# Value matmuls in rows of twelve, the misc bank's uses spread, a free signal raised earlier and one low part on GpSimd

## What was changed

The value matmuls of a group of three tiles are no longer issued in thirds (two matmuls, four records in the trace, per slot) but all six (twelve records) in one slot: 1, 3, 7 and 9 of a pair. ScalarE's copies of the outputs stand in the same slots. The table of misc uses is reordered: OHA comes at the end of slots 1 and 7, OHB early in slots 2 and 8 with a TURN at the end of the same slot, the other TURN in slots 4 and 10. In the last layer VectorE raises the signal for the free h_max and y buffers before the experts instead of behind its low parts; GpSimd computes the second half of the low part of ffn_w2, ahead of its store of the last expert tile; the numbers of the waits follow.

```diff
@@ -311,6 +311,7 @@
         s_fraw = [sem(f"ffn_raw_loaded{c}") for c in range(3)]
         s_fh = sem("ffn_high_parts_ready")
         s_fl = sem("ffn_low_parts_ready")
+        s_flp = sem("ffn_low_part_of_pool_ready")
         s_safe = sem("indices_outside_last_slot_ready")
         s_lhot = sem("last_slot_rows_marked")
         s_lsp = sem("last_slot_marks_in_psum")
@@ -375,16 +376,16 @@
                 return None if first else (TURN, n, 1, -1)
 
             return ((this_head(T1B), this_head(CL)),
+                    (None, this_head(OHA)),
+                    (this_head(OHB), turn_last(0)),
                     (None, None),
-                    (this_head(OHA), this_head(OHB)),
-                    (None, None),
-                    (turn_last(0), turn_last(1)),
+                    (turn_last(1), None),
                     (next_head(T1A), None),
                     (next_head(T1B), next_head(CL)),
+                    (None, next_head(OHA)),
+                    (next_head(OHB), turn(0)),
                     (None, None),
-                    (next_head(OHA), next_head(OHB)),
-                    (None, None),
-                    (turn(0), turn(1)),
+                    (turn(1), None),
                     (head_after(T1A), None))[i]
 
         def uses_in(slots, first, last):
@@ -412,6 +413,8 @@
         END = PROLOGUE + FIRST_USES + USES * (PAIRS - 2) + uses_in(SLOTS, False, True)
         LAST_TURN = tuple((1, 2 * PAIRS - 1, TURN, n, END + n) for n in range(2))
 
+        OUTPUTS_AT = {1: -1, HT: 0, QT + 1: 1, QT + HT: 2}
+
         def pair_at(u):
 
             return u // (H // 2), u % (H // 2)
@@ -437,7 +440,7 @@
 
         def marked_at(u, h):
 
-            return around(u, QT * (1 - h) + 2)[1][0][-1]
+            return around(u, QT * (1 - h) + 2)[0][0][-1]
 
 
         def xp_bank(half):
@@ -665,6 +668,10 @@
 
                     pool.wait_ge(s_safe, 1)
                     gather_results(0, moe_dram[0:ROWS - P, :], safe_at, lambda t, n: 2 * n + t)
+                    half = slice(KC * G // 2, KC * G)
+                    pool.wait_ge(s_fh, 4)
+                    pool.tensor_tensor(f_lo[1][:, half], f_raw[:, 1, half], f_hi[1][:, half].bitcast(F32),
+                                       ALU.subtract).then_inc(s_flp, 1)
                 pool.wait_ge(s_ya, k + 1 + 1)
                 pool.wait_ge(s_yd, k + 1 + 1)
                 first, count = slot_rows(k)
@@ -744,14 +751,6 @@
                                    k_lh[h][:, at], start=False, stop=True)
                 mm.then_inc(s_scores, 1)
 
-            def outputs(h, g, part):
-
-                for kt in range(2 * part, 2 * part + 2):
-                    half = kt % 2
-                    mm = pe.matmul(pv_bank[half * D:(half + 1) * D, 0:HALF], v_rows[h][:, kt, :],
-                                   probsT[:, g % 2, kt, :], start=(part == 0), stop=(part == 2))
-                return mm
-
             misc_use(FIRST_HEAD)
             head_ready(0, OHB)
             scores(0)
@@ -761,7 +760,6 @@
 
             def pair(u):
                 for i in range(SLOTS):
-                    g = i // HT
                     m1, m2 = around(u, i)
 
                     pe.wait_ge(s_probs, SLOTS * u + i + 1)
@@ -781,27 +779,26 @@
                             mm = pe.transpose(pt_bank[:, bank, kt * P:(kt + 1) * P],
                                               probs[:, i % 2, (bank * HT + kt) * P:(bank * HT + kt + 1) * P], ident)
                         mm.then_inc(s_ptp, 1)
-                    if g >= 1:
-                        half_outputs(u, g - 1, i % HT)
-                    elif not isinstance(u, int) or u:
-                        half_outputs(u - 1, 3, i % HT)
+                    if i in OUTPUTS_AT and (OUTPUTS_AT[i] >= 0 or not isinstance(u, int) or u):
+                        group = OUTPUTS_AT[i]
+                        half_outputs(*((u, group) if group >= 0 else (u - 1, 3)))
                     misc_use(m2)
 
-            def half_outputs(u, g, part):
-                if part == 0:
-
-                    pe.wait_ge(s_pta, SLOTS * u + HT * (g + 1) + 1)
-                    pe.wait_ge(s_ptd, SLOTS * u + HT * (g + 1) + 1)
-                    pe.wait_ge(s_vsp, 2 * u + g // 2 + 1)
-
-                    pe.wait_ge(s_outT, 4 * u + g + 1)
-                mm = outputs(g // 2, g, part)
-                if part == 2:
-                    mm.then_inc(s_pv, 1)
+            def half_outputs(u, g):
+
+                pe.wait_ge(s_pta, SLOTS * u + HT * (g + 1) + 1)
+                pe.wait_ge(s_ptd, SLOTS * u + HT * (g + 1) + 1)
+                pe.wait_ge(s_vsp, 2 * u + g // 2 + 1)
+
+                pe.wait_ge(s_outT, 4 * u + g + 1)
+                for kt in range(QT):
+                    half = kt % 2
+                    mm = pe.matmul(pv_bank[half * D:(half + 1) * D, 0:HALF], v_rows[g // 2][:, kt, :],
+                                   probsT[:, g % 2, kt, :], start=(kt < 2), stop=(kt >= QT - 2))
+                mm.then_inc(s_pv, 1)
 
             loop_pairs(pe, pair)
-            for part in range(3):
-                half_outputs(PAIRS - 1, 3, part)
+            half_outputs(PAIRS - 1, 3)
             misc_use(LAST_TURN)
 
 
@@ -955,7 +952,9 @@
                         if gc == 0:
 
                             pe.wait_ge(s_fh, 2 * i + 2)
-                            pe.wait_ge(s_fl, 2 * i + 2)
+                            pe.wait_ge(s_fl, (2, 3, 5)[i])
+                            if i == 1:
+                                pe.wait_ge(s_flp, 1)
                         wh = f_hi[i][:].rearrange("p (c n) -> p c n", c=KC)
                         wl = f_lo[i][:].rearrange("p (c n) -> p c n", c=KC)
                         for kc in range(KC):
@@ -966,7 +965,7 @@
                 if not last:
                     turn_combined(g + 1)
                 pe.wait_ge(s_fh, 8)
-                pe.wait_ge(s_fl, 8)
+                pe.wait_ge(s_fl, 7)
                 wh = f_hi[3][:].rearrange("p (c n) -> p c n", c=GC)
                 wl = f_lo[3][:].rearrange("p (c n) -> p c n", c=GC)
                 for t in range(2):
@@ -1061,11 +1060,9 @@
                             q_high(to, 2 * u + 2 - to, turned_at(u, to))
                         else:
                             k_high(to, 2 * u + 2 - to)
-                    if i % HT == HT - 1:
-                        if i >= HT:
-                            copy_outputs(u, i // HT - 1)
-                        elif not isinstance(u, int) or u:
-                            copy_outputs(u - 1, 3)
+                    if i in OUTPUTS_AT and (OUTPUTS_AT[i] >= 0 or not isinstance(u, int) or u):
+                        group = OUTPUTS_AT[i]
+                        copy_outputs(*((u, group) if group >= 0 else (u - 1, 3)))
 
             loop_pairs(act, pair)
             copy_outputs(PAIRS - 1, 3)
@@ -1456,6 +1453,8 @@
             dve.sem_inc(s_split_d, 8)
             dve.sem_inc(s_hl, 2)
             dve.sem_inc(s_yd, 1)
+            dve.sem_inc(s_fmx, 2)
+            dve.sem_inc(s_fyd, 1)
 
             def split_low(j, c):
                 dve.wait_ge(s_split_a, 8 * j + c + 1 + 8)
@@ -1520,9 +1519,9 @@
                                       hT_hi[:, 4 * half:4 * half + 4, 0:P].bitcast(F32),
                                       ALU.subtract).then_inc(s_hl, 1)
                 if last:
-                    for i in (0, 1):
-                        ffn_low(i, 0)
-                        ffn_low(i, 1)
+                    ffn_low(0, 0)
+                    ffn_low(0, 1)
+                    ffn_low(1, 0)
                 else:
                     rows_low(k + 1, after)
                     split_low(k + 1, 2)
@@ -1592,8 +1591,6 @@
             for i in (2, 3):
                 ffn_low(i, 0)
                 ffn_low(i, 1)
-            dve.sem_inc(s_fmx, 2)
-            dve.sem_inc(s_fyd, 1)
 
             def last_layer(g, last):
                 for gc in range(GC):
```

## The computation

```python
q_assign = argmax(q_n . c_n); k_assign = argmax(k_n . c_n)      # 16 clusters
scores = scale * np.matmul(q, k.transpose(0, 1, 3, 2))
scores = np.where(q_assign[..., None] == k_assign[..., None, :], scores, -1e9)
attn = softmax(scores); out = np.matmul(attn, v)
...
x = out as (1536, 512)                                           # heads side by side
top2 of noisy gate logits; out[mask] += w * (np.maximum(x[mask] @ w1[e], 0) @ w2[e])
...
h = np.maximum(np.maximum(x @ w1, x @ w2), x @ w3)               # 512 -> 768
return h @ w_out                                                 # 768 -> 512
```

## The kernel as it stood

| what | value |
|---|---|
| median of three runs | 958.42 us |
| profiled execution, its own time | 959.51 us |
| span of the profile | 957.7 us |
| TensorE busy | 890.5 us (93%) |
| VectorE, ScalarE, GpSimd busy | 585.6, 484.9, 149.7 us |
| window 150 to 180 us (attention): TensorE, VectorE, ScalarE busy | 29.57, 22.16, 20.87 of 30 us |
| window 730 to 760 us (into the last layer): TensorE busy, granted clock | 22.12 of 30 us, 0.83 |
| wait of TensorE at the first matmul of the last layer, for the free signal of L1595 | 3.5 us, once |

### Profiler output for the unedited kernel

The page is one execution under the profiler, slowest core; times in us unless marked ns, Lnnn a source line. Parts: engine busy times, 40 slices in busy tenths (PEclk is TensorE's granted clock), DMA queues, the critical chain, the costliest instruction groups (busy, mean ns, idle before and its releaser), DMA issues.

```text
span 957.7 us, 17295 instructions
## 1 busy us (share of the span) xinstructions
PE 890.5 (93%) x5783; PEld 755.6 (79%) x5783; DVE 585.6 (61%) x929; ACT 484.9 (51%) x842; POOL 149.7 (16%) x162
## 2 busy tenths in 40 slices
PE   5999999999999429999999999999996999999998
PEld 4767766776776229998989989898884999999997
DVE  4777677777777567767667676586767423323322
ACT  4776777677676226756547464574646111111111
POOL 2222222222221011111011110111104011011000
PEclk9999999999999759999999999999998999999999
DMA  5112112112100067968878678796784021021000
GB/s 114 26 42 52 41 25 66 41 25 49 34 25 17 17 232 245 374 218 261 272 236 302 216 254 279 236 298 208 246 321 145 24 66 44 22 66 49 17 23 23
DMA packets 119661, 125.62 MB, mean 131 GB/s; under 512 B 45520, under 2 KB 90704, under 8 KB 119632
## 3 DMA queue, kind: packets, MB, share of 16 engines
q1 hardware_dynamic: 112944, 102.69, 34.2%
q0 software_dynamic: 6688, 22.55, 7.2%
HBM read 110.80 MB, written 14.42 MB: 131 GB/s over the span
## 4 chain that ended last, share of the span: by engine, by line
PE 77%; DVE 12%; issue 5%; ACT 3%; DMA 1%; DVEq 0%; SPq 0%; POOL 0%; ACTq 0%; POOLq 0%
PE ps L834 18%; PE ps L836 18%; PE ps L835 18%; PE ps L751 6%; PE ps L781 4%; PE ps L741 3%; PE ps L706 3%; PE ps L717 2%; PE ps L743 2%; DVE negmax L1314 2%; PE ps L703 1%; DVE q_hl L1257 1%; DVE w_lo L1462 1%; PE ps L827 1%; DVE ffn_w_lo L1481 1%
## 5 line engine op out<-in xcount | busy, mean ns | idle before, releaser
L1462 DVE TENSOR_TENSOR w_lo<-raw,w_hi 128x1024 fp32r<-128x1024 f32 x152 | 182.2, 1223 | 72.6 <-ACT w_hi L1092 72.3
L1092 ACT CAST w_hi<-raw 128x1024 fp32r<-128x1024 f32 x152 | 155.5, 1052 | 49.8 <-PE ps L836 49.8
L834 PE MATMUL ps<-xT_hi,ffn_w_hi 128*128 128x256 f32 x432 | 123.4, 286 | 5.2 <-DVEq L1595 3.5
L835 PE MATMUL ps<-xT_lo,ffn_w_hi 128*128 128x256 f32 x432 | 122.9, 284 | 0.0
L836 PE MATMUL ps<-xT_hi,ffn_w_lo 128*128 128x256 f32 x432 | 122.8, 284 | 0.0
L834 PE MATMUL ps<-xT_hi,w_hi 128*128 128x256 f32 x384 | 109.8, 286 | 2.4 <-DVE xT_lo L1470 1.9
L1314 DVE TENSOR_REDUCE negmax<-ps 128x1 f32<-128x768 f32 x96 | 91.6, 954 | 31.9 <-PE ps L743 31.4
L836 PE MATMUL ps<-xT_hi,w_lo 128*128 128x256 f32 x384 | 109.6, 285 | 0.0
L835 PE MATMUL ps<-xT_lo,w_hi 128*128 128x256 f32 x384 | 109.6, 285 | 0.0
L834 PE MATMUL ps<-w_hi,hT_hi 128*128 128x512 f32 x248 | 98.2, 396 | 1.9 <-DVE hT_lo L1518 1.9
L836 PE MATMUL ps<-w_hi,hT_lo 128*128 128x512 f32 x248 | 96.7, 390 | 0.0
(11 more groups left out here) (196 smaller groups left out, 1647.7 us busy)
## 6 DMA issues: line engine op xcount, KB each, us to landing
raw<-in_moe_w SPq DMA_DIRECT2D x152, 512.0 KB, 4.6
expert_out<-y_sb POOLq DMA_DIRECT2D x12, 512.0 KB, 3.5
f_raw<-in_ffn_w SPq DMA_DIRECT2D x3, 1536.0 KB, 13.5
qk<-in_q SPq DMA_DIRECT2D x16, 192.0 KB, 2.8
qk<-in_k SPq DMA_DIRECT2D x16, 192.0 KB, 3.3
vals<-in_v SPq DMA_DIRECT2D x16, 192.0 KB, 3.3
x<-x_pair SPq DMA_DIRECT2D x8, 384.0 KB, 3.0
out<-y_sb SPq DMA_DIRECT2D x6, 512.0 KB, 2.8
```

Source lines behind the costliest of these rows:

```text
L834: pe.matmul(dst, a_hi, b_hi, start=first, stop=False)
L835: pe.matmul(dst, a_hi, b_lo, start=False, stop=False)
L1092: act.copy(w_part(0, c), raw[:, c, :]).then_inc(s_split_a, 1)
L1462: dve.tensor_tensor(w_part(1, c), raw[:, c, :], w_part(0, c).bitcast(F32), ALU.subtract).then_inc(s_split_d, 1)
```

## Expected

TensorE was taken to set the pace in attention. From 958.4 us, less 8 (rows), 3 (waits for copied outputs) and 3.5 (last layer), plus 30 (TURN waits), came 974; forecast 971 us for possibly shorter ScalarE operations, range 949 to 984.

## Timing with the edit

New time over old: 1.0548, so slower.

The changed kernel takes 1011.5 us (median of four runs, 1010.94 to 1013.71) against 958.62 us: a ratio of 1.0548 (95% interval 1.0528 to 1.0568), slower by about 53 us. The way was forecast, the size was not: 971 us with a range up to 984.

A forecast was written before the change was run, and what follows sets the result against it.

The forecast's parts named there:

- the wait itself: In attention, TensorE stands still before TURN for up to 2.3 us, taken as 2.0, in fifteen half pairs: 30 us lost.
- The gain of the rows: In attention, 96 value rows become 32, at about 0.12 us per row start: some 8 us gained.
- The last layer: VectorE has one low part less before the combination (1.75 us), first matmul skips two low parts (2.10 us): about 3.5 us gained.
- The other side: In attention, ScalarE's list is shorter or far enough ahead, bank free in time, only gains left: 944 us; chance of faster 0.22.

## Afterwards

### Why the direction was right and the size was wrong

**Main cause.** The new order of the misc uses of the single bank puts ScalarE behind the value row, and TensorE then waits for ScalarE. ScalarE waits at the end of slots 1 and 7 for OHA (the first transposed cluster marks), which TensorE issues only after a value row of 2.1 us; it idles 2.39 us there, and afterwards needs 4.4 us for two mark copies, the high part of k, the outputs' copy, the exponential and two more mark copies before the bank is free for TURN (the turning back of the outputs). TensorE stands still there for up to 2.44 us, fourteen times, 33.5 us in all. With the old order put back and the rows of twelve kept, the kernel took 957.2 us in place of 1011.5; with the new order alone and the value matmuls still in thirds it took 986.8 us; with one operation of 0.83 us taken out of that part of ScalarE's list, the wait fell from 2.44 to 1.58 us.

**The step that failed: the sum had no term for the clock.** The prediction (971 us, range 949 to 984) counted the wait itself, 2.0 us in fifteen half pairs, and took all other work at the speed of the kernel before. In the changed kernel the granted clock falls at each of these waits from the upper level, 2.4 GHz, to the lower, 1.2 GHz, and the scores and transposes behind take 1.42 and 1.38 us in place of about 0.8 and 0.75. With nine extra matmuls in the wait, which leave TURN where it was, the clock stayed at 1.00 and the kernel took 982.6 us: 29 us of the 53 are the clock, the larger part of the loss. Without that term the range ended 27 us too low; at the full clock the time would have lain inside it. The Trainium skill, in "TensorE: Matmul & The Clock Gate", section "What's actually happening", says that the clock has only these two levels; the trace agrees (score matmuls start 0.32 us apart where the granted clock is 0.50, and 0.18 where it is 1.00).

**The wait was sized nearly rightly.** Forecast were up to 2.3 us and 2.0 as likely, 30 us in all; measured were 2.44 (33.5 us in all), and 0.36 before OHB, the second marks (5.3 us in all), which the sum had left out. With the TURN behind OHB moved two slots later the kernel took 984.9 us, and the next scores and transposes waited 1.2 and 0.5 us for ScalarE: the wait belongs to ScalarE's list and not to the bank alone.

**The gain of the rows was put too low, but little of it can be had.** A row of twelve takes 2.09 us to the next start, three rows of four 0.79 each, so a group saves 0.28 us, 9 us in 32 groups: the 8 us forecast, which rested on an estimate of 0.12 us for starting a row that was not worked out, were about right for this part. The forecast left out that transposes with scores directly behind take 0.57 us and not 0.75, in the slots that lost their value matmuls. By the balance of the kernel with the old order the gain is some 15 us: a half pair takes 18.62 us in place of 18.78, 2.5 us less in sixteen, with 13 us more waits. The Trainium skill, "TensorEngine Tiling (Array Packing)", section "Key Properties", says that a change of the tiling mode drains the engine; the trace agrees in that fewer changes between 64-column and full-width matmuls took less time, but no run here isolates the drain. Those waits leave 2 us: ScalarE's copy of the outputs has to wait for the end of the row, and the uses of the bank have less work between them.

**The last layer gave nothing, where 3.5 us were forecast.** The prediction added up what VectorE no longer does. GpSimd's low part runs 4.21 us, and the VectorE scaling that started beside it took 3.67 us in place of 0.48, as in each of the five kernels run here that had this low part on GpSimd, and in none of the three without; from the matmuls on the last tile's rows to the turning of the combined rows it is 7.5 us in the changed kernel and 6.0 before, so 1.5 us were lost where 1.75 were to be gained. The Trainium skill, "SBUF — State Buffer", section "Who interferes with whom", has a port pair that VectorE and GpSimd share, and says that against a VectorE operation in a two-port mode, which scalings of this kind can enter, whoever comes first holds it for the whole instruction. The trace agrees, since the scaling ended 0.28 us behind GpSimd's operation; the mode itself shows in no run here. VectorE's free signal, raised before the experts, did start the first matmul 1.7 us earlier, but at the lower clock, and with that change alone the kernel's time differed by nothing that can be measured (ratio 1.0000, 0.9987 to 1.0012).

**The other side did not come.** The prediction's way to a faster kernel was that ScalarE runs far enough ahead. It can't: its idle time lies before OHA, in the wait for the value row, and work that stands behind OHA in its list can't be drawn into it unless the list itself is reordered, as with the 0.83 us above.

The parts add up as follows, to within the scatter of the runs: rows and last layer with the old order, 2 us faster; the new order's waits at full clock, 25 us (982.6 less 957.2); the clock, 29 us.

### What to carry to other kernels

Before a signal is put behind a longer block, list what the engine that waits for it does next, in its own order, up to the point where it gives something back; the wait is that list less the other engine's work, and a busy share of 70% says nothing about it. For a wait of TensorE that comes back in every round, price also the case that the work behind it runs at the lower clock; and where a wait can't be avoided, work in it that nobody needs can pay (29 us over fourteen waits here). Two operations on VectorE and GpSimd side by side are not free until a trace shows both at their own lengths.

### What the runs showed of the hardware that was not expected

The length of a single wait did not decide whether the clock fell. With one operation of 0.83 us moved ahead in ScalarE's list it fell behind most waits of 1.58 us, with one of 0.36 us just ahead and only transposes and marks between (mean clock 0.93 in attention); with the new order alone it stayed up behind waits of 1.9 us that came after a row of value matmuls (0.99). Nor did the work around it decide alone: in one and the same kernel, with the same matmuls ahead, the clock fell behind the wait of 1.58 us that ended at 155.44 us (0.53 from 155.4 to 158 us), and stayed up behind the equal wait that ended at 195.86 us (1.00 from 196 to 199 us). What decides was not tried.

Eighteen records of matmuls in the wait, 2.27 us of work whose result nobody reads, made the kernel 29 us faster.
